# Layer 1's results turned back to rows by the DMA's transpose in a two-layer mixture of experts

### Which function is being tuned?

```python
def _moe_ref(x, w_gate, w1, w2):
    logits = x @ w_gate
    expert_idx = np.argmax(logits, axis=1)
    probs = softmax(logits)                      # the sum gets + 1e-9
    gate_w = probs[np.arange(N), expert_idx]
    for e in range(E):
        mask = expert_idx == e
        out[mask] = gate_w[mask, None] * (np.maximum(x[mask] @ w1[e], 0.0) @ w2[e])

def _moe2_ref(x, w_gate, w_output_gate, w1, w2):
    # the same, and each row times eom[mask, e] as well
    eom = 1.0 / (1.0 + np.exp(-(x @ w_output_gate)))

# N = 24576, D = 128, E = 8, F = 1024
out = _moe2_ref(_moe_ref(attention(q, kv, w_sr)))
```

### What was edited?

Layer 1's result now goes two ways out of PSUM. `oT` remains for the two gate matrices alone, so `tile_rows` multiplies by 16 columns and not 144. A second copy by ScalarE writes the result as 16-bit halves, a transposing DMA in SyncE's queue turns it (`turn_mid`), and GpSimd copies the turned halves into the rows to be scattered (`lines`). The rows are not multiplied by layer 1's gate any more: the tag of a row carries that gate on, VectorE multiplies it into layer 2's gate (steps `inv` and `gate`), and only the logits are multiplied as before. SyncE's queue has layer 1 in the order that layer 2 has. At the border of the layers VectorE's wait for `scattered` moves from the end of layer 1's last tile to the place where that tile's rows are written. The transposes of the two layers use the same buffers, so the first two of layer 2 wait for the last of layer 1. Cut to its core:

```diff
--- before.py
+++ after.py
...
@@ -235,6 +235,7 @@
         x_whole = w_raw[:, 0, 0:2 * BLOCK].rearrange("p (k t) -> p k t", k=2)
         y_halves = w_raw[:, 0, 2 * BLOCK:4 * BLOCK].bitcast(U16).rearrange("p (k t) -> p k t", k=2)
         y_turned = w_raw[:, 1, 0:2 * BLOCK].bitcast(U16).rearrange("p (k r d) -> p k r d", k=2, d=D)
+        mid_turned = w_raw[:, 1, 0:2 * BLOCK].bitcast(U16).rearrange("p (k s d) -> p k s d", k=2, s=SUB)
         y_whole = w_raw[:, 1, 2 * BLOCK:3 * BLOCK].rearrange("p (s d) -> p s d", d=D)
 
         psum = ctx.enter_context(nc.psum_tensor("psum", [P, 8, 512], F32))
@@ -255,13 +256,13 @@
 
         def rows_ps(n):
 
-            w = n * E + P
+            w = E + P if n == 1 else 2 * E
             return bank[7 if n == 1 else 6][:, 0:SUB * w].rearrange("p (s c) -> p s c", c=w)
 
 
         STEPS = {
             1: ["top", "below", "scaled", "cand", "best", "onehot", "sum", "placed", "den"],
-            2: ["skip", "top", "below", "cand", "best", "onehot", "opened", "open_z", "sum", "eps", "den", "placed"],
+            2: ["skip", "top", "below", "cand", "best", "onehot", "opened", "open_z", "sum", "eps", "den", "inv", "placed"],
         }
 
         class Route:
@@ -379,6 +380,13 @@
                 after("eps")
                 wait(dve, r.exp_done, i, 2 * r.exps, r.exps * gc + 2)
                 done(nc.vector.scalar_tensor_tensor(den_g[:, 2], open_e[:, :], 1.0, den_g[:, 1], ALU.add, ALU.mult))
+            elif name == "gate" and r.n == 2:
+                after("inv")
+                gate = r.rows[:, g, :, GATE].bitcast(F32)
+                nc.vector.tensor_tensor(gate, gate, den_g[:, 0], ALU.mult)
+            elif name == "inv":
+                after("den")
+                done(nc.vector.reciprocal(den_g[:, 0], den_g[:, 2]))
             elif name == "gate":
                 after("den")
                 nc.vector.reciprocal(r.rows[:, g, :, GATE].bitcast(F32), den_g[:, 2])
@@ -408,6 +416,17 @@
                 ns = len(r.steps)
                 wait(act, r.route_step, i, 2 * ns, ns * gc + r.steps.index("open_z") + 1)
                 nc.scalar.activation(open_e[:, :], open_z[:, :], ACT.Exp, scale=-1.0).then_inc(r.exp_done, 1)
+
+        def lines(pool, i, gc, left_out=0):
+
+            g = gc % 2
+            for h in range(2):
+                at = slice(h * SUB, (h + 1) * SUB)
+                wait(pool, r2.row_step, i, UNROLL * r2.row_steps, r2.row_steps * (2 * gc + h) + 1)
+                pool.sem_inc(r2.halve_go, 1)
+                wait(pool, mid_in[h], i, 32, 16 * (gc + 1 - left_out))
+                pool.sem_inc(r2.halve_go, 1)
+                pool.tensor_copy(r2.rows[:, g, at, 0:D].bitcast(U16), mid_turned[:, h]).then_inc(r2.halved, 1)
 
         def halve(pool, r, i, gc):
 
...
@@ -834,9 +855,21 @@
                     if layer_of(i, c, n).n == 2 and live(i, c, limit[0], UNROLL):
                         wait(sp, yT_done, i, UNROLL, c + 1)
                         sp.sem_inc(load_go, 1)
-                        wait(sp, y_joined, i, UNROLL, c - 1 - TILES)
+                        if at(i, c, TILES) or at(i, c, TILES + 1):
+                            sp.wait_ge(r2.halved, TILES - 1 + c)
+                        else:
+                            wait(sp, y_joined, i, UNROLL, c - 1 - TILES)
                         sp.sem_inc(load_go, 1)
                         sp.dma_start_transpose(y_turned[:, c % 2], y_halves[:, c % 2]).then_inc(y_in[c % 2], 16)
+
+                def turn_mid(i, c, more=0):
+
+                    if live(i, c, limit[0], UNROLL):
+                        wait(sp, r2.halved, i, UNROLL, c - 1 + more)
+                        sp.sem_inc(load_go, 1)
+                        wait(sp, yT_done, i, UNROLL, c + 1)
+                        sp.sem_inc(load_go, 1)
+                        sp.dma_start_transpose(y_turned[:, c % 2], y_halves[:, c % 2]).then_inc(mid_in[c % 2], 16)
 
                 def first_w(layer, c, m):
 
@@ -883,14 +916,12 @@
                         tag_row = tag_row[0] if tag_row else x_rows[c - 2]
                         next_w(i, c + 2, n, sel, 0)
                         if layer_of(i, c, n).n == 1:
-                            next_x(i, c + 3, n, row)
-                            next_tags(i, c + 1, n, tag_row)
-                            next_w(i, c + 2, n, sel, 1)
-                        turn_y(i, c - 1, n)
-                        if layer_of(i, c, n).n == 2:
-                            next_x(i, c + 3, n, row)
-                            next_w(i, c + 2, n, sel, 1)
-                            next_tags(i, c + 1, n, tag_row)
+                            turn_mid(i, c - 1)
+                        elif not at(i, c, TILES):
+                            turn_y(i, c - 1, n)
+                        next_x(i, c + 3, n, row)
+                        next_w(i, c + 2, n, sel, 1)
+                        next_tags(i, c + 1, n, tag_row)
                         if at(i, c, TILES - 3 * UNROLL):
                             early(plan2, layers[2])
                         if isinstance(i, int) and i == TIT - 3:
...
@@ -1061,14 +1095,14 @@
 
                 with pool.Fori(0, TIT - 2) as i:
                     for gc in range(2):
-                        halve(pool, r2, i, gc)
+                        lines(pool, i, gc)
                         for h in range(2):
                             scatter(pool, r2, i, gc, h)
                 last = layers[1].last(pool, plan1)
                 with pool.If_ne(pool.to_reg(last), 0):
                     for i in (TIT - 2, TIT - 1):
                         for gc in range(2):
-                            halve(pool, r2, i, gc)
+                            lines(pool, i, gc)
                             for h in range(2):
                                 scatter(pool, r2, i, gc, h)
                     for g in range(2):
...
@@ -1414,11 +1449,11 @@
                     if layer_of(i, c, n).n == 1 and tile_live(i, c):
                         if at(i, c, 0):
                             pe.wait_ge(oT_done, NBLK)
-                        wait(pe, yT_done, i, UNROLL, c + 1)
+                        wait(pe, flat_done, i, UNROLL, c + 1)
                         wait(pe, row_step, i, RS * UNROLL, RS * c)
                         for s in range(SUB):
                             part = oT[:, c % 2, s * P:(s + 1) * P]
-                            ins = nc.tensor.matmul(rows_ps(2)[:, s, :], part, gates[1][:, :], start=True, stop=True)
+                            ins = nc.tensor.matmul(rows_ps(2)[:, s, :], part, gates[1][:, 0:2 * E], start=True, stop=True)
                         ins.then_inc(row_done, 1)
 
                 def placed_by(pe, r, group):
...
@@ -1607,12 +1644,20 @@
                     wait(act, down_done, i, HP * UNROLL, HP * (c + 1))
                     if layer_of(i, c, n).n == 1:
                         wait(act, row_done, i, UNROLL, c - 1)
-                        nc.scalar.activation(oT[:, c % 2, :], bank[4][:, 0:BLOCK], ACT.Copy).then_inc(yT_done, 1)
+                        nc.scalar.activation(oT[:, c % 2, :], bank[4][:, 0:BLOCK], ACT.Copy).then_inc(flat_done, 1)
+                        wait(act, mid_in[c % 2], i, 32, 16 * (c // 2 - (left_out[0] if at(i, c, TILES - 1) else 0)))
+                    elif at(i, c, TILES) or at(i, c, TILES + 1):
+                        act.wait_ge(mid_in[c % 2], 16 * (TILES // 2 - left_out[0]))
                     else:
                         wait(act, y_in[c % 2], i, 32, 16 * (c // 2) - 16 * (TILES // 2))
-                        nc.scalar.activation(y_halves[:, c % 2].rearrange("p (k t) -> p k t", k=2),
-                                             bank[4][:, 0:BLOCK].bitcast(U16).rearrange("p (t k) -> p k t", k=2),
+                    halves, whole = y_halves[:, c % 2], bank[4][:, 0:BLOCK].bitcast(U16)
+                    if layer_of(i, c, n).n == 1:
+                        nc.scalar.activation(halves.rearrange("p (s k t) -> p s k t", s=SUB, k=2),
+                                             whole.rearrange("p (s t k) -> p s k t", s=SUB, k=2),
                                              ACT.Copy).then_inc(yT_done, 1)
+                    else:
+                        nc.scalar.activation(halves.rearrange("p (k t) -> p k t", k=2),
+                                             whole.rearrange("p (t k) -> p k t", k=2), ACT.Copy).then_inc(yT_done, 1)
 
                 def tile_body(i, n):
                     for c in range(UNROLL):
...
@@ -1645,11 +1695,13 @@
                     act.sem_inc(h_hi_done, HP * UNROLL)
                     act.wait_ge(yT_done, TILES - UNROLL - 1)
                     act.sem_inc(yT_done, UNROLL)
+                    act.wait_ge(flat_done, TILES - UNROLL - 1)
+                    act.sem_inc(flat_done, UNROLL)
                     act.wait_ge(r2.exp_done, 2 * (r2.groups - 4) + 1)
                     act.sem_inc(r2.exp_done, 4)
 
                 attention(act, body, lead)
```

(39 more changed lines are left out.)

### What did one profiled run look like?

One profiled execution on the slowest core, in us unless ns is written; L12 is line 12 of the kernel. 1 busy time (PEld: TensorE's weight loads), 2 busy tenths in 40 slices (PEclk: granted clock), 3 DMA queues, 4 the chain that ended last, 5 costly groups with the idle time before them and its releaser, 6 DMA issues. The chain is left out here.

```text
span 1833.5 us, 53627 instructions
## 1 busy us (share of the span) xinstructions
PE 1794.8 (98%) x15116; PEld 1772.1 (97%) x15116; DVE 1395.5 (76%) x3635; ACT 1211.0 (66%) x2533; POOL 856.5 (47%) x1019
## 2 busy tenths in 40 slices
PE   8999999999999999999999999999899999999997
PEld 7999999999999999999999999999899999999997
DVE  6778888888888887787777778876566766666765
ACT  4777777777777665666666666655467676667675
POOL 6467764467775443444444434443333333333334
PEclk9999999999999999999999999999999999999999
DMA  8245442145452422221262122262333326263232
GB/s 333 102 157 187 163 162 75 55 156 181 163 190 100 119 81 67 55 58 53 53 190 53 53 53 55 56 191 48 81 70 76 73 72 201 72 198 73 72 73 63
DMA packets 301245, 198.61 MB, mean 108 GB/s; under 512 B 231829, under 2 KB 258580, under 8 KB 297568
## 3 DMA queue, kind: packets, MB, share of 16 engines
q1 hardware_dynamic: 275840, 146.86, 28.8%
q0 software_dynamic: 25312, 50.64, 7.5%
HBM read 71.79 MB, written 87.59 MB: 87 GB/s over the span
## 5 line engine op out<-in xcount | busy, mean ns | idle before, releaser
L1819 DVE SCALAR_TENSOR_TENSOR h_lo<-psum,h_hi 128x512 fp32r<-128x512 f32 x800 | 542.5, 688 | 252.1 <-ACT h_hi L1600 244.5
L1600 ACT ACTIVATE h_hi<-psum 128x512 fp32r<-128x512 f32 x800 | 472.4, 596 | 380.9 <-PE psum L1390 375.8
L1096 POOL DMA_INDIRECT out<-rows x200 | 196.5, 983 | 357.3 <-DVE rows L1852 316.0
L438 POOL DMA_INDIRECT y_bucket<-kv_store,place x200 | 197.5, 987 | 351.9 <-DVE place L391 299.0
L1390 PE MATMUL psum<-x_hi,w 128*128 128x256 f32 x1600 | 332.1, 283 | 0.9 <-DMA w<-w_table 0.9
L1390 PE MATMUL psum<-x_hi,w_split 128*128 128x256 f32 x1600 | 308.9, 278 | 11.1 <-DMA w_split<-w_table 4.8
L1407 PE MATMUL psum<-h_hi,w 128*128 128x256 f32 x1600 | 306.0, 277 | 0.0
L438 POOL DMA_INDIRECT x_bucket<-rows,place x192 | 190.8, 994 | 233.3 <-DVE place L391 153.4
L1390 PEld LDWEIGHTS psum<-x_hi,w_split 128*128 128x128 f32 x1600 | 257.5, 188 | 12.8 <-issue 8.3
L1390 PEld LDWEIGHTS psum<-x_hi,w 128*128 128x128 f32 x1600 | 263.8, 188 | 1.4 <-DMA w<-w_table 1.1
L1407 PEld LDWEIGHTS psum<-h_hi,w 128*128 128x128 f32 x1600 | 256.8, 188 | 0.0
(11 more groups left out here) (181 smaller groups left out, 4389.5 us busy)
## 6 DMA issues: line engine op xcount, KB each, us to landing
w_table<-w_split SPq DMA_DIRECT2D x64, 512.0 KB, 4.1
w_raw<-in_moe_w SPq DMA_DIRECT2D x64, 256.0 KB, 4.4
kv_store<-in_kv SPq DMA_DIRECT2D x24, 512.0 KB, 10.7
q_in<-in_q SPq DMA_DIRECT2D x48, 256.0 KB, 2.7
w<-w_table SPq DMA_DIRECT2D x12, 1024.0 KB, 6.6
w_split<-w_table SPq DMA_DIRECT2D x8, 1024.0 KB, 6.2
kv_hi<-w_table SPq DMA_DIRECT2D x5, 1024.0 KB
y_bucket<-kv_store,place POOLq DMA_INDIRECT x200, 2.5
```

The source lines that it names most:

```text
L438: nc.gpsimd.indirect_dma_start(r.bucket[:, :], bass.IndirectOffsetOnAxis(r.place[:, g, s:s + 1], 0), r.rows[:, g, s, :], None, bounds_chec ...
L1096: nc.gpsimd.indirect_dma_start(out[:, :], bass.IndirectOffsetOnAxis(rows[:, g, s, ID:ID + 1], 0), rows[:, g, s, 0:D].bitcast(F32), None, b ...
L1600: nc.scalar.activation(h_hi[:, p, :], bank[p][:, :], ACT.Relu).then_inc(h_hi_done, 1)
L1819: nc.vector.scalar_tensor_tensor(h_lo[:, p, :], bank[p][:, :], 0.0, h_hi[:, p, :].bitcast(F32), ALU.max, ALU.subtract).then_inc(h_lo_done, 1)
```

### How fast was the old version?

| what | value |
|---|---|
| time, median of 3 runs | 1845.1 us (1844.25 to 1847.52) |
| the profiled execution's own time | 1835.28 us |
| its span in the profile | 1833.5 us |
| TensorE matmul busy | 1794.8 us (98%) |
| VectorE busy | 1395.5 us (76%) |
| ScalarE busy | 1211.0 us (66%) |
| GpSimd busy | 856.5 us (47%) |
| mean granted TensorE clock | 0.997 |

### What did the forecast say?

The prediction took TensorE to bound layer 1. From 1845.1 us it took 20 us for the narrower products and 3 us at the border, and added 5 us for expert changes: 1827 us, range 1817 to 1839 us.

### What happened to the run time?

Slower: a run takes 1.8% more time than it did.

The kernel became slower: 1875.6 us against 1844.7 us, medians of ten runs each. The ratio is 1.0182 (95% interval 1.0147 to 1.0216), so the change costs 27 to 40 us.

What follows compares the result with a forecast made beforehand.

Steps and rivals of the forecast that it cites:

- The four passes start 0.15 us apart and would start 0.10 us apart: 0.2 us a tile, 20 us.: Layer 1's two fp32 products per tile: dropping 128 of 144 columns saves 0.2 us a tile, 20 us over 100 tiles.
- Every bit of time taken off its instruction stream shortens the kernel.: Layer 1's steady part: TensorE is busy 50.00 of 50 us, so any time taken off its instructions shortens the kernel.
- The wait at the border moves: about 3 us saved.: Border of the layers: TensorE's 3.5 us wait for VectorE moves a tile later, past the scatter, saving about 3 us.
- ScalarE's second copy lies off the path.: Layer 1: ScalarE's 0.60 us copy, some 5 us in 50 atop 31.3, is off the path while nothing is late.
- Six or seven changes of expert at 0.8 us more give back 5 us.: SyncE's queue at expert changes: added transposes and waits ahead of loads lose about 0.8 us each, 5 us in all.
- the strongest way to a slower kernel: SyncE's queue delays loads 3 to 4 us per expert change, ScalarE's chain 0.1 us a tile: 1850 us; slower 0.07.

### Why was the prediction wrong?

The prediction was 1827 us, faster by 18; the kernel took 1875.6 us against 1844.7, slower by 1.8%. Two causes made it slower, one worth about 14 us and one about 17 us of TensorE's time in the traces.

**The main causes.** First, the narrow gate product puts TensorE into a slower pace. With 16 columns the four fp32 passes per tile start 112 ns apart and not 122 ns, and the 48 products of 256 columns that follow start 118 ns apart and not 113 ns, at a granted clock of 1.00 in both. That is 6.20 us a steady tile where it was 6.04, 13.9 us over layer 1's tiles outside the stretches named next and tiles 48 to 50, where experts change. It was shown both ways: with the product put back to 144 columns and the rest of the change kept, the tile took 6.04 us and the kernel 1867.9 us; with 16 columns as the only edit to the kernel before, the tile took 6.20 us and the kernel 1856.6 us. Second, the added transposing DMA costs SyncE 1.2 us a tile. For most tiles that is free, but in tiles 7 to 10 the same queue also closes the buckets and reads the plan entry by entry, and its round grew from 7.7 to 8.9 us against 6 us of TensorE's work: tokens came late, TensorE waited, its mean granted clock there fell from 1.00 to 0.90, and those tiles took 34.6 us and not 25.7. Around the border of the layers five tiles took 45.5 us and not 37.7. With the DMA left out of the changed kernel the two stretches took 29.0 and 36.9 us and the kernel 1858.2 us; with the DMA left out and 144 columns the kernel took 1848.3 us, 0.25% over the kernel before (0.00 to 0.51%).

**"The four passes start 0.15 us apart and would start 0.10 us apart: 0.2 us a tile, 20 us."** This is the step that failed. The term was put at 20 us saved and came out as 13.9 us lost, in two parts. The saving itself was mis-sized. The 0.15 us was worked out as (0.74 - 0.286) / 3 from a group in which three short products of the routing stand right in front and the first two passes start 0.21 us apart; in the other groups the starts are 122 ns apart. The 0.10 us came from another stage; here no width gave less than 112 ns. The narrowing saves 0.04 us a tile, about 4 us in all. A distance between starts has to be read from starts.

**"Every bit of time taken off its instruction stream shortens the kernel."** The other part is this premise. TensorE did bound layer 1, but the other 48 products of the tile did not keep their pace: they lost about 0.2 us a tile where the passes saved 0.04. The prediction took the durations of untouched instructions as fixed. The trace of the kernel before held a warning: in layer 2 the same products ran at 113 ns in some stretches and 118 ns in others (5.44 and 5.65 us a tile).

**"The wait at the border moves: about 3 us saved."** The mechanism was right, the wait fell from 3.5 to 0.6 us. The gain did not reach the end, since with the added DMA the five tiles at the border took 7.9 us more.

**"ScalarE's second copy lies off the path."** Right where it was tested: it takes 0.59 us a tile, and with it kept, but 144 columns and no added DMA, the steady tile was the 6.04 us of the kernel before.

**"Six or seven changes of expert at 0.8 us more give back 5 us."** The queue was the right place to look, but the added queue work cost about 19 us in the traces and not 5, and half of it at a place that the term left out. The 0.8 us was read from windows as if each held one change; SyncE loads the weights of three experts close together near 1530 and near 1615 us, and of two near 1215 us. Layer 1 makes five changes: three at tiles 48 to 50, which lost 1.9 us together, and two around the border, where 7.9 us were lost. The other 8.9 us were lost in tiles 7 to 10, where no expert changes and the queue has extra duties. The prediction named the queue as the strongest way to a slower kernel, and priced it at expert changes alone. A sum over one round of the queue would have shown it: 7.7 us already, and 1.2 us to come.

### What carries over to other kernels?

When TensorE is full, look at the distance between starts of the products that the change does not touch: narrowing a product next to them can move their pace by 4%, which here cost five times what the narrow product saved. And before another DMA goes into a queue, add up one round of that queue in each stage, the unusual ones above all; a queue that is free on average can be full for a few tiles (four here, at 8.9 us a round against 6 us), and late tokens there can cost the clock as well (0.90 granted in those four). Parts of a change that can be split are worth timing alone.

### What did the runs show of the hardware?

The 256-column products (fp32 rounded, a weight load each) have two steady distances between starts, 113 and 118 ns, at the same granted clock of 1.00. In every trace the distance held as long as nothing broke the stream, and changed only behind short products or a wait: in layer 2 of the kernel before, tiles 115 to 147 all took 5.44 us, tiles 151 to 161 all 5.65 us, and tiles from 165 on 5.44 us again, with changes of expert between them. With four fp32 passes of 144 columns in every tile (122 ns apart) it was always 113 ns in steady layer 1 (four kernels traced); with 16 or 128 columns (112 ns apart) always 118 ns (four kernels traced). In layer 2 the distance is not fixed by the code: the kernel before and the same kernel with 16 columns in layer 1's gate product have the same layer 2, and its last 36 tiles took 206.8 us in the traced execution of one and 214.3 us in that of the other. Three of the eight traced executions had the slow pace in these tiles.

Why the pace follows the passes ahead was not shown; that both flip between 128 and 144 columns fits the weight load being the longer part of a pass up to there. How often a given kernel falls into either pace in layer 2 was not measured.
